# Value products in runs of six, hash parts in one step, and mask rows on GpSimd's DMA queue

**Profiler page.** How to read it: one execution, slowest core, us unless ns; L and a number is a source line. 1 busy time by engine, 2 the same in 40 slices (tenths; PEclk the granted TensorE clock), 3 DMA queues, 4 the chain that set the end, 5 groups by cost and what they waited for, 6 DMA issues and landing times.

```text
span 505.2 us, 8872 instructions
## 1 busy us (share of the span) xinstructions
PE 473.0 (94%) x2988; PEld 355.5 (70%) x2989; DVE 337.8 (67%) x794; ACT 269.8 (53%) x550; POOL 40.7 (8%) x58
## 2 busy tenths in 40 slices
PE   5499899999999999999999967999999999999994
PEld 2176566767667666675666635998989898989893
DVE  2077577767768777779777584858586776768641
ACT  2067466665666656665666442737364554647330
POOL 7100000000000000000022040010100000010101
PEclk9989899999999999999999979999999999999998
DMA  5858355595566759735624227375755748393300
GB/s 135 191 121 199 70 127 125 171 215 161 124 148 189 169 131 325 183 129 121 189 102 147 91 85 273 114 272 195 249 205 208 250 153 307 109 346 105 144 1 28
DMA packets 59213, 83.44 MB, mean 165 GB/s; under 512 B 29936, under 2 KB 32752, under 8 KB 59185
## 3 DMA queue, kind: packets, MB, share of 16 engines
q1 hardware_dynamic: 56624, 75.55, 51.8%
q0 software_dynamic: 2560, 7.52, 4.3%
HBM read 47.24 MB, written 16.81 MB: 127 GB/s over the span
## 4 chain that ended last, share of the span: by engine, by line
PE 82%; DVE 6%; SPq 4%; DMA 4%; issue 1%; POOL 1%; ACT 1%; POOLq 0%; DVEq 0%; ACTq 0%
PE score_ps L1021 18%; PE score_ps L1036 18%; PE score_ps L878 14%; PE pv_ps L906 13%; PE pT_ps L891 10%; DMA hi_mask<-mask_rows 2%; SPq L264 2%; PE prep_ps L848 2%; PE prep_ps L918 2%; PE prep_ps L838 2%; DVE negmax L618 2%; PE pT_ps L1006 1%; PE prep_ps L919 1%; SPq L268 1%; DVE probsT L632 1%
## 5 line engine op out<-in xcount | busy, mean ns | idle before, releaser
L618 DVE TENSOR_REDUCE negmax<-score_ps 128x1 f32<-128x768 f32 x96 | 91.8, 956 | 61.0 <-PE score_ps L878 57.8
L466 ACT ACTIVATE probs<-score_ps,exp_bias,exp_scale 128x768 f32<-128x768 f32 x96 | 95.3, 992 | 10.6 <-DVE exp_bias L622 4.5
L478 ACT ACTIVATE probsT<-pT_ps 128x384 f32<-128x384 f32 x96 | 47.0, 490 | 84.5 <-PE pT_ps L891 83.4
L906 PE MATMUL pv_ps<-probsT,v_in 128*64 128x384 f32 x384 | 82.5, 511 | 0.7 <-ACT xT_half L486 0.7
L891 PE MATMUL pT_ps<-ident,probs 128*128 128x128 f32 x576 | 79.4, 274 | 2.4 <-DVE probsT L632 2.3
L891 PEld LDWEIGHTS pT_ps<-ident,probs 128*128 128x128 f32 x576 | 68.8, 142 | 8.0 <-issue 5.0
L878 PE MATMUL score_ps<-hi_mask 128*128 128x384 f32 x192 | 60.4, 396 | 9.1 <-POOLq L398 6.7
L878 PEld LDWEIGHTS score_ps<-hi_mask 128*128 128x128 f32 x192 | 29.5, 194 | 54.8 <-issue 54.8
L545 ACT ACTIVATE w_hi<-w_raw 128x512 fp32r<-128x512 f32 x64 | 40.0, 625 | 35.1 <-PE score_ps L1036 35.1
L632 DVE COPY probsT<-pT_ps 128x384 f32<-128x384 f32 x96 | 52.9, 551 | 2.1 <-PE pT_ps L891 2.1
L1036 PE MATMUL score_ps<-w_hi,h_hi 128*128 128x512 f32 x128 | 51.0, 399 | 0.0
(11 more groups left out here) (131 smaller groups left out, 612.8 us busy)
## 6 DMA issues: line engine op xcount, KB each, us to landing
w_raw<-in_moe_w SPq DMA_DIRECT2D x16, 2048.0 KB
dispatch<-zero_row SPq DMA_DIRECT2D x6, 1028.0 KB, 5.5
lo_hi<-low_high SPq DMA_DIRECT2D x15, 384.0 KB, 4.7
lo_hi<-high_low SPq DMA_DIRECT2D x15, 384.0 KB, 6.0
slots<-dispatch SPq DMA_DIRECT2D x8, 514.0 KB, 3.7
q_in<-in_q SPq DMA_DIRECT2D x32, 96.0 KB, 2.6
k_in<-in_k SPq DMA_DIRECT2D x16, 192.0 KB, 3.1
v_in<-in_v SPq DMA_DIRECT2D x8, 384.0 KB, 3.9
```

The costliest lines, as they stand in the source:

```text
L466: act.activation(probs[:, t % NP, :].rearrange("p (a c) -> p a c", a=2), score_ps[t % 2][:, :, 0:HALF], ACT.Exp, bias=exp_bias[:, t:t + 1] ...
L478: act.activation(probsT[:, j // JH, h, JH:J, (j % JH) * P:(j % JH + 1) * P], pT_ps[1][:, 0:HALF].rearrange("p (a c) -> p a c", a=JH), ACT. ...
L618: ve.tensor_reduce(negmax[:, t:t + 1], score_ps[t % 2][:, :, 0:HALF], AX.XY, ALU.max, negate=True).then_inc(s.max_done, 1)
L906: last = pe.matmul(pv_ps[D * h:D * h + D, 0:HALF], v_in[:, par, h, kt, :], probsT[:, half, h, kt, :], start=(kt == 0), stop=(kt == J - 1))
```

**Starting point.**

| what | before |
|---|---|
| median of 3 runs | 508.66 us (508.45 to 510.49) |
| profiled execution | 505.2 us span on the one core (no time of its own stands beside it) |
| TensorE matmul busy | 473.0 us, 94% of the span |
| VectorE busy | 337.8 us, 67% |
| ScalarE busy | 269.8 us, 53% |
| GpSimd busy | 40.7 us, 8% |
| chain of work that ended last, TensorE's share | 82% |
| row maximum, L618, VectorE, mean of one | 956 ns |
| exponential, L466, ScalarE, mean of one | 992 ns |
| value products, L906, TensorE, 384 records | 82.5 us busy |
| pair 4, tile 0 to pair 5, tile 0 (about 33.2 us) | TensorE busy without a gap, VectorE 24.2 us, ScalarE 20.8 us |

**Computes.**

```python
q_bits = (np.einsum('bhsd,dk->bhsk', q, proj) > 0)      # k_bits likewise
mask = q_bucket[:, :, :, None] == k_bucket[:, :, None, :]
scores = np.where(mask, scale * np.matmul(q, k.transpose(0, 1, 3, 2)), -1000000000.0)
attn = np.exp(scores - np.max(scores, axis=-1, keepdims=True))
attn = attn / (np.sum(attn, axis=-1, keepdims=True) + 1e-09)
x = np.matmul(attn, v)                                  # then laid out as 1536 tokens x 512
...
expert_idx = np.argmax(x @ w_gate, axis=1)
h = np.maximum(np.einsum('ecd,edf->ecf', disp, w1), 0.0)
y = np.einsum('ecf,efd->ecd', h, w2)
out[i] = gate_w[i] * y[expert_idx[i], pos[i]]
```

**Change tried.** The value products are regrouped: the six k-tiles of a half are issued one behind the other, those of half 1 of the pair before at tile 4, those of half 0 at tile 10. Both hash parts are issued at tile 5, where part 0 stood at tile 4 and part 1 at tile 5. The mask rows of pair 0 are moved as before; those of pairs 1 to 7 are issued by GpSimd's queue, where SyncE issued them between the load of v and that of q and k. The semaphore counts follow.

```diff
...
@@ in the program of SyncE
-            def move_masks(par, n=8):
+            def move_masks(par, n):
                 for dst, src in mask_moves(par)[0:n]:
-                    sp.dma_start(dst, src).then_inc(s.masks_moved, 16)
+                    sp.dma_start(dst, src).then_inc(s.first_masks, 16)
...
                 load_v(i, par)
-                sp.wait_ge(s.masks_done, i + 1)
-                move_masks(par)
                 if qk:
                     load_qk(i + 2, par)
...
             load_v(1, 1)
-            sp.wait_ge(s.masks_done, 2)
-            sp.wait_ge(s.rows_zeroed, 2)
-            move_masks(1)
             load_qk(3, 1)
...
@@ in the program of GpSimd
             gp.sem_inc(s.parts_moved, 4 * 16)
-            gp.sem_inc(s.masks_moved, 2 * 16)
+
+            def move_masks(i, par):
+
+                gp.wait_ge(s.masks_done, i + 1)
+                for dst, src in mask_moves(par):
+                    gp.dma_start(dst, src).then_inc(s.masks_moved, 16)
+
+            for i in range(1, PAIRS):
+                move_masks(i, i % 2)
...
@@ in the program of VectorE, masks(i)
-                if warm:
-                    ve.wait_ge(s.masks_moved, i * MOVES)
+                if isinstance(i, int) and i == 1:
+                    ve.wait_ge(s.first_masks, 6 * 16)
+                    ve.wait_ge(s.parts_moved, MOVES)
+                elif warm:
+                    ve.wait_ge(s.masks_moved, i * MOVES - MOVES)
...
@@ in the program of TensorE
                     pe.wait_ge(s.parts_moved, i * MOVES + MOVES)
-                    pe.wait_ge(s.masks_moved, i * MOVES + MOVES)
+                    if isinstance(i, int) and i == 0:
+                        pe.wait_ge(s.first_masks, 6 * 16)
+                    else:
+                        pe.wait_ge(s.masks_moved, i * MOVES)
...
+            def value_run(i, half, par, warm):
+
+                for kt in range(J):
+                    values(i, half, kt, par, warm)
+
...
-                    if nxt and t < UNITS + 2:
+                    if nxt and t < UNITS:
                         prep_unit(i + 1, t, 1 - par, tails)
-                    if prev and t < 2:
-                        values(i - 1, 0, 4 + t, 1 - par, prev_warm)
-                    elif prev and t < 8:
-                        values(i - 1, 1, t - 2, 1 - par, prev_warm)
-                    elif t >= 8:
-                        values(i, 0, t - 8, par, warm)
+                    if nxt and t == UNITS + 1:
+                        prep_unit(i + 1, UNITS, 1 - par, tails)
+                        prep_unit(i + 1, UNITS + 1, 1 - par, tails)
+                    if prev and t == 4:
+                        value_run(i - 1, 1, 1 - par, prev_warm)
+                    if t == TILES - 2:
+                        value_run(i, 0, par, warm)
...
-            for t in range(8):
-                if t < 2:
-                    transpose_probs(PAIRS - 1, TILES - 2 + t, True)
-                    values(PAIRS - 1, 0, 4 + t, 1, True)
-                else:
-                    if t == 7:
-                        pe.wait_ge(s.pT0_copied, PAIRS * TILES)
-                        positions(2 * B - 2)
-                    values(PAIRS - 1, 1, t - 2, 1, True)
-                if t == 2:
+            transpose_probs(PAIRS - 1, TILES - 2, True)
+            transpose_probs(PAIRS - 1, TILES - 1, True)
+            for kt in range(J):
+                if kt == J - 1:
+                    pe.wait_ge(s.pT0_copied, PAIRS * TILES)
+                    positions(2 * B - 2)
+                values(PAIRS - 1, 1, kt, 1, True)
+                if kt == 0:
                     tail(PAIRS - 1, 0, [(s.tail_read, PAIRS * 2 - 2)])
...
```

More of the change, by code:

```diff
@@ L186, in build_program @@
         names = """rows_zeroed const_g const_v const_d zeroed qk_even qk_odd v_loaded
-            prep_T high_ready low_ready bits_ps bits_sbuf masks_done first_moved parts_moved masks_moved scores_ready max_done bias_ready
+            prep_T high_ready low_ready bits_ps bits_sbuf masks_done first_moved first_masks parts_moved masks_moved scores_ready max_done bias_ready
             exp_done pT0 pT1 pT0_copied pT1_copied pv_done xT_ready tail_ps logits_read tail_read sums_ready
@@ L321, in _ @@
             fill(PAIRS - 3)
-            sp.wait_ge(s.masks_moved, PAIRS * MOVES)
+            sp.wait_ge(s.masks_moved, (PAIRS - 1) * MOVES)
             sp.wait_ge(s.pv_done, PAIRS * 2 - 2)
@@ L763, in _ @@
             ve.wait_ge(s.parts_moved, PAIRS * MOVES)
-            ve.wait_ge(s.masks_moved, PAIRS * MOVES)
+            ve.wait_ge(s.masks_moved, (PAIRS - 1) * MOVES)
             w1_low(0)
```

**After the run.** The edit cost 1.5% of the run time.

The changed kernel took 517.42 us (median of 4 runs, 515.69 to 517.75) where the kernel before took 508.62 us: a ratio of 1.0154, with a 95% interval of 1.0125 to 1.0183. It is 8.8 us slower. The profiled execution spans 515.6 us.

The account below looks back on a forecast made before the run. TensorE was taken to bound attention's middle pairs. Keeping 0.9 us a pair, 5.5 us over pairs 1 to 6, plus 2 us for pair 1's wait, gave about 7 us saved: 501.5 us, 496 to 508 us.

Parts of the forecast that it names:

- A value call in a run costs less than one between other work: Middle pairs of attention: a spread call costs 0.25 to 0.3 us more; with one hash step, 2.5 to 3 us a pair.
- Most of it goes into the loop of scores, maximum and exponential, but 0.9 us a pair is kept: Attention's double buffer: 1.7 us a tile against TensorE's 1.4 us without a value call; 5.5 us kept over pairs 1 to 6.
- the loss of pair 0: Pair 0 of attention, with less work between runs, like pair 7: claimed to keep nothing of the saving.
- Pair 1's wait of 2.32 us goes: Pair 1's wait for mask rows should go, as GpSimd issues them earlier: 2 us gained.
- Nothing at the end of the program changes: End of the program: the prediction's sum had no term there.
- The named way to slower, mask rows that land late: GpSimd's queue in attention: 3 us later would hold back six pairs, about 515 us; chance of slower overall 0.15.

**Why the prediction was wrong.**

The forecast was 501.5 us (496 to 508), faster; measured were 517.42 us, 8.8 us slower than before. The main causes are two, one from each part of the change. The runs of value products made attention 5.6 us longer than the same kernel with the value calls spread over the tiles (269.0 against 263.5 us), because TensorE then waits for VectorE; with the runs alone, the mask rows issued as before, the kernel took 513.12 us against 508.26 us. And the 56 DMAs moved to GpSimd's queue made GpSimd's DRAIN at the end of the program 4.63 us longer (7.48 against 2.85 us), in which every engine stands still. Against them stands what the moved mask rows gained in attention: 3.6 us in the profiled runs, about 3 us by the times (4.63 us of DRAIN, and 1.6 us slower in all with the mask rows alone).

- *A value call in a run costs less than one between other work.* Right, and sized low. Twelve spread calls cost 12 x (0.80 + 0.18) us a pair, the 0.18 us being what the transposes ahead take longer; two runs cost about 2 x (4.02 + 0.2) us. That is some 3.3 us a pair, where the forecast had 2.5 to 3 us with the hash step. The Trainium skill, page "TensorEngine Tiling (Array Packing)", section "Key Properties", says that a change of tiling mode drains TensorE. The trace fits it, since the value products use tiles of 128 by 64 and their neighbours tiles of 128 by 128: the 0.18 us, and the 0.80 us of a spread call against 0.67 us in a run, would be the price. That a drain is what costs them, no run shows.
- *Most of it goes into the loop of scores, maximum and exponential, but 0.9 us a pair is kept.* Here the forecast failed first: the mechanism was right, the wait was mis-sized. It gave the light tiles 6 to 10 about 0.3 us each and the preparing tiles 0.5 us together, 2 us a pair. In the trace tiles 7 to 9 took 2.27, 1.80 and 1.73 us where 1.38 us of work were to do, and tile 10 lost another 0.3 us: 2.0 us. Three preparing tiles took 2.05 us where the one without waits took 1.69 us, and tile 4, ahead of the run, lost 0.4 us: 1.5 us. That is 3.5 us, a little more than the runs save, and the middle pairs came out at 33.0 us at best, 0.3 us above the 32.7 us with spread calls (the 33.2 us that the forecast named for such a pair is 32.8 us in the trace, 154.07 to 186.89 us). Tiles 8 to 10 lost near the 0.3 us forecast; the miss lies in tile 7 and the preparing tiles. What the forecast left out is VectorE's own time: a tile needs its maximum, two small steps and a copy, 1.6 us, and 2.05 us with a step of preparation, the very pace of the preparing tiles. VectorE gets no scores during a run (3.46 us idle in the one looked at), so it has to do a pair's work in what is left between the runs.
- *Only the loop was looked at, in an even pair.* Single delays of VectorE, hidden before behind TensorE, come out as well: pair 3 took 33.95 us (32.90 with spread calls), pair 6, in which VectorE also routes tokens, 34.54 us (33.28 us), and pair 0, where the spread calls had filled waits, 27.84 us to pair 1 (26.04 us). These three pairs are 4.1 of the 5.6 us that attention lost, and the forecast had put the loss of pair 0 at nothing.
- That the waits for VectorE are the cause is shown by a row maximum over half of the columns, the other half left out: the kernel with the runs alone became 13.6 us faster (513.12 to 499.55 us), 13.5 us of it in attention, and the kernel before did not change (ratio 0.9998).
- *Pair 1's wait of 2.32 us goes.* Right, and about the 2 us forecast. With the mask rows alone moved, attention was 3.6 us shorter, but not all of it is the wait: in the profiled run of the kernel before TensorE, idle for 2.3 us, had its granted clock at the lower of its two levels (1.2 GHz) for 3.4 us from 53.8 us on, at the end of that wait. With 56 small DMAs added to the kernel before, the wait was 2.06 us, no such stretch followed, and attention took 265.2 us, so the wait alone is worth about 1.7 us (265.2 against 263.5 us).
- *Nothing at the end of the program changes.* This is the second step that failed: it was not said, but the sum put it at nothing, and it cost 4.63 us. With the mask rows alone moved, the kernel took 509.85 us against 508.26 us: the gain in attention was eaten by the DRAIN, which was 7.48 us there too. With 56 small, useless DMAs on GpSimd's queue in the kernel before, the time rose by 5.2 us (508.58 to 513.83 us), with the same DRAIN.
- *The named way to slower, mask rows that land late.* Its time, 515 us, was near by chance, for its mechanism did not happen: the mask rows landed in 3.9 us, and no pair from 1 on waited for them.

What is not settled is a part of the profiled difference of 10.3 us: 1.9 us in attention and 4.6 us in the DRAIN leave 3.8 us. Pair 0's first maximum started at 28.4 us and not at 26.9 us. In all four kernels with the runs, the moved mask rows or both it was 28.0 to 28.4 us, in the four others 26.9 to 27.4 us, though with the runs alone nothing ahead of it had changed; in the former the first six transposes of q took 1.33 us to the next start and in the latter 0.71 us. Why is open. And the first expert product took 12.9 us and not 11.4 us, with the granted clock at 0.60 of full speed between 316 and 320 us. All three kernels with runs showed that stretch, but so did the kernel before with the shorter maximum (14.2 us for that product), so it isn't put down to the runs.

**What to carry to other kernels.**

Work that is spread between the steps of a chain feeds the other engines while it costs its own engine switches: before such work is gathered into runs, compare the time that the next engine needs for one step with what is left of a step on the first engine. Here 1.38 us of scores and transposes were set against 1.6 us of VectorE, so between the runs VectorE and its loop set the pace. And a DMA moved to another queue is paid for where that queue is closed, too: look at the instructions that end the program, which the busy times leave out; here 56 DMAs more on GpSimd's queue cost 4.63 us there.

**What the runs showed of the hardware.**

GpSimd's DRAIN at the end of the program grew with what was issued on its queue, not with the bytes and not by whether it was waited for: 2.85 us with 34 DMAs, 7.48 us with 90 (three kernels, within 1 ns), some 83 ns for each DMA of 32 packets. Counts in between were not measured. With 146 it was 2.36 us, as if 118 of them no longer counted; where that happens isn't known from these runs. The Trainium skill, page "VectorE: DVE Perf Modes", section "The DRAIN you can't avoid", gives the DRAIN that ends a program as a constant of about 12 ns on all engines; SyncE's took 13 ns here and VectorE's 17 ns, but GpSimd's does not agree with it, nor does the one on TensorE's weight loads (3.05 us), and the measurement decides.
